# Both products of the first network as seven block products, the norm's division behind the second product

## The edit

Second product: now also seven block products per macro of two halves (sums over 8 tiles, 2 tiles of outputs each), in the order P7, P1, P2, P6, P5, P3, P4. The sums of blocks of w2 are made once, in the last macro of the first stage (8 passes over 128x1024, and four blocks of w2 are split there or, as REST_LO_AT says, during the first macro of the second stage). The sums of blocks of h are made on VectorE for every macro (t_step: 20 passes over 128x768), and the high and low parts are now those of seven blocks of 8 tiles instead of four (28 pairs of tiles per macro where there were 16). The ring has four pairs of tiles. Of h, C11 and C12 are stored with the relu applied, C21 and C22 without it, as before; theirs is applied where they are read.

Norm: g_ln is multiplied into w1 by GpSimd at the start; 1/std isn't applied to x any more. The variance comes from three small matmuls per half (24 large ones for means and variances become 12), goes through memory, is turned into 1/std once for all tokens, and multiplies the sums of the second product (scale_sum) before x is added (add_x). The sums over groups and squares are all on VectorE now, none on GpSimd.

Around these: in the first stage the block product P3 of the block before runs after P7 instead of before it, P6 before P2, and the plan of attention and norm is shifted; a few matmuls on the identity are added ahead of the first product (warm); seven groups of attention instead of six come before or within the first pass; w_in is loaded and split at the end of the second stage, by ScalarE and VectorE instead of GpSimd.

```diff
+ORDER = (P7, P1, P2, P6, P5, P3, P4)
+PLACE = {p: i for i, p in enumerate(ORDER)}
...
-    def scale_half(eng, m, half):
-        eng.wait_ge(rstd_done, m * 2 + half + 1)
-        for k in range(KC):
-            mul = nc.vector.scalar_tensor_tensor(xn[:, half, k, :], xn[:, half, k, :], g_sb[:, k:k + 1], rstd[:, :],
-                                          ALU.mult, ALU.mult)
-        mul.then_inc(xn_done[half], 1)
...
+    def ring_free(eng, m, p, sub):
+        n = m * NB + PLACE[p]
+        if sub == SUBS - 1:
+            eng.wait_ge(down_done, n * 2)
+        else:
+            eng.wait_ge(d_sub_done, n * (SUBS - 1) + sub - SUBS + 2)
...
+            def weight_scaled(f, blocks):
+                for block in blocks:
+                    k = 2 if block in (RAW_A12, RAW_A22) else 0
+                    raw = w1_raw[f][:, 1, block, :].rearrange("p (k n) -> p k n", n=P)
+                    nc.gpsimd.tensor_tensor(raw, raw, g_sb[:, k:k + 2].unsqueeze(2).to_broadcast([P, 2, P]),
+                                            ALU.mult).then_inc(w1_scaled, 1)
...
+            def variance(h):
+                pe.wait_ge(sqsum_done, h + 1)
+                need(pe, var_kept, h)
+                for i in range(GH):
+                    mm = nc.tensor.matmul(ps_var(i), ln_sq[:, group_cols(i)], mean_col[:, :], start=True, stop=True)
+                mm.then_inc(var_done, 1)
...
+            def bank_free(m, p, d):
+                if p == P7:
+                    need(pe, d21_added, m * 2 - 1 + d)
+                elif p == P1:
+                    need(pe, scaled, m * 4 - 3)
+                elif p == P2:
+                    pe.wait_ge(d1_copied, m * 2 + d + 1)
+                elif p == P5:
+                    pe.wait_ge(du2_copied, m * 2 + d + 1)
+                elif p == P3:
+                    pe.wait_ge(d22_added, m * 2 + d + 1)
+                elif p == P4:
+                    pe.wait_ge(d7_copied, m * 2 + d + 1)
+            def down_product(m, p):
+                i = PLACE[p]
+                half = KP // 2
+                for c in range(2):
+                    for d in range(2):
+                        if c == 0:
+                            bank_free(m, p, d)
+                        for k in range(half):
+                            kt, sub, cols = c * half + k, c * 2 + k // 2, slice(d * P, (d + 1) * P)
+                            if d == 0 and k % 2 == 0:
+                                pe.wait_ge(hl_done, m * (NB * SUBS) + i * SUBS + sub + 1)
+                            first, last = kt == 0 and p in (P7, P1), kt == KP - 1
+                            mm = split_product(down_bank(p, d), w2h[p][:, kt, cols], w2l[p][:, kt, cols],
+                                               hh[sub % RING][:, k % 2, :], hl[sub % RING][:, k % 2, :], first, last, True)
+                            if last:
+                                mm.then_inc(down_done, 1)
+                            elif d == 1 and k % 2 == 1:
+                                mm.then_inc(d_sub_done, 1)
+            def down(m):
+                for p in ORDER:
+                    down_product(m, p)
...
+                to = hh[sub % RING][:, :, :]
+                tiles = slice(2 * sub, 2 * sub + 2)
+                if p in (P7, P6):
+                    nc.scalar.copy(to, h_raw[sub % RING][:, :, :]).then_inc(hh_done, 1)
+                elif p in (P2, P3):
+                    nc.scalar.activation(to, (h_b21 if p == P2 else h_b22)[:, tiles, :], ACT.Relu).then_inc(hh_done, 1)
+                else:
+                    nc.scalar.copy(to, {P1: h_b11, P5: h_b12, P4: h_b21}[p][:, tiles, :]).then_inc(hh_done, 1)
...
+            def add_d22(m):
+                for d in range(2):
+                    dve.wait_ge(down_done, down_count(m, P5, d))
+                    dve.wait_ge(d7_copied, m * 2 + d + 1)
+                    nc.vector.tensor_tensor(d_p7[:, d, :], down_bank(P5, d), d_p7[:, d, :], ALU.add).then_inc(d22_added, 1)
+            def add_d21(m):
+                for d in range(2):
+                    dve.wait_ge(down_done, down_count(m, P4, d))
+                    dve.wait_ge(du2_copied, m * 2 + d + 1)
+                    nc.vector.tensor_tensor(d_u2[:, d, :], down_bank(P4, d), d_u2[:, d, :], ALU.add).then_inc(d21_added, 1)
...
+            def scale_sum(m, c):
+                if c == C11:
+                    dve.wait_ge(down_done, down_count(m, P2))
+                    dve.wait_ge(r_in[0], m * 16 + 16)
+                    mul = nc.vector.tensor_tensor(d_tmp[:, :, :], down_banks(BK_DA), wide_r(r_a), ALU.mult)
+                elif c == C22:
+                    dve.wait_ge(d22_added, m * 2 + 2)
+                    dve.wait_ge(r_in[1], m * 16 + 16)
+                    mul = nc.vector.tensor_tensor(d_p7[:, :, :], d_p7[:, :, :], wide_r(r_b), ALU.mult)
+                elif c == C12:
+                    dve.wait_ge(down_done, down_count(m, P3))
+                    mul = nc.vector.tensor_tensor(d_tmp[:, :, :], down_banks(BK_DB), wide_r(r_b), ALU.mult)
+                else:
+                    dve.wait_ge(d21_added, m * 2 + 2)
+                    mul = nc.vector.tensor_tensor(d_u2[:, :, :], d_u2[:, :, :], wide_r(r_a), ALU.mult)
+                mul.then_inc(scaled, 1)
...
+                nc.vector.tensor_tensor(x_res[slot][:, :, :], x_res[slot][:, :, :], source[:, :, :],
+                                        ALU.add).then_inc(x2_done, 1)
...
+            def down(m, begun=False, kept=True):
+                for p in ORDER:
+                    for c in range(2):
+                        subs = (2 * c, 2 * c + 1)
+                        for sub in subs:
+                            if p in (P7, P1, P6) and not (begun and p == P7 and c == 0):
+                                t_step(m, p, sub)
+                        for sub in subs:
+                            if not (begun and p == P7 and c == 0):
+                                hidden_lo(m, p, sub)
+                        for sub in subs:
+                            if p in (P2, P5):
+                                t_step(m, p, sub)
+                        if p == P7 and c == 0 and kept:
+                            add_d21(m - 1)
+                        if p == P1 and kept:
+                            scale_sum(m - 1, C21) if c == 0 else add_x(m - 1, C21)
+                        if p == P3 and c == 0:
+                            add_d22(m)
+                        if p == P3 and c == 1:
+                            scale_sum(m, C11)
+                            add_x(m, C11)
+                            scale_sum(m, C22)
+                            add_x(m, C22)
+                        if p == P4 and c == 1:
+                            scale_sum(m, C12)
+                            add_x(m, C12)
+                        if begun and (PLACE[p], c) in REST_LO_AT:
+                            for part in range(PARTS):
+                                w2_lo(REST_LO_AT[PLACE[p], c], part)
...
+            add_d21(NM - 1)
+            scale_sum(NM - 1, C21)
+            add_x(NM - 1, C21)
+            for k in range(KC):
+                dve.wait_ge(wih_done, k + 1)
+                nc.vector.tensor_tensor(wil[:, k, :], wi_raw[:, k, :], wih[:, k, :].bitcast(F32),
+                                        ALU.subtract).then_inc(wil_done, 1)
...
+REST_LO_AT = {(0, 0): P2, (0, 1): P6, (2, 0): P5, (3, 0): P3, (5, 0): P4}
...
+            def t_step(m, p, sub):
+                n, tiles = m * (5 * SUBS), slice(2 * sub, 2 * sub + 2)
+                b11, b12, b21, b22 = (b[:, tiles, :] for b in (h_b11, h_b12, h_b21, h_b22))
+                ring = h_raw[sub % RING][:, :, :]
+                if p in (P7, P6):
+                    if is_first(m) and p == P7:
+                        dve.wait_ge((p1_done, p7_done, p6_done, c11_done)[sub], NM * FP)
+                    else:
+                        ring_free(dve, m, p, sub)
+                if p == P7:
+                    dve.wait_ge(b12_in, m * 16 + 16)
+                    dve.wait_ge(b22_in, m * 16 + 16)
+                    nc.vector.scalar_tensor_tensor(ring, b22, 0.0, b12, ALU.max, ALU.subtract).then_inc(t_done, 1)
+                elif p == P1:
+                    dve.wait_ge(b11_in, m * 16 + 16)
+                    dve.wait_ge(t_done, n + sub + 1)
+                    nc.vector.tensor_tensor(b12, b12, b11, ALU.subtract).then_inc(t_done, 1)
+                elif p == P2:
+                    dve.wait_ge(t_done, n + SUBS + sub + 1)
+                    dve.wait_ge(hl_done, m * (NB * SUBS) + PLACE[P2] * SUBS + sub + 1)
+                    nc.vector.scalar_tensor_tensor(b21, b21, 0.0, b12, ALU.max, ALU.add).then_inc(t_done, 1)
+                elif p == P6:
+                    dve.wait_ge(t_done, n + SUBS + sub + 1)
+                    nc.vector.scalar_tensor_tensor(ring, b22, 0.0, b12, ALU.max, ALU.subtract).then_inc(t_done, 1)
+                else:
+                    dve.wait_ge(t_done, n + 2 * SUBS + sub + 1)
```

(186 more changed lines are left out.)

891 lines of the change are left out of this document (459 added, 432 removed).

## What the kernel has to compute

```python
# attention in chunks of 64 over (8, 8, 576, 64), float32; x = its output, (8, 576, 512)
mu = np.mean(x, axis=-1, keepdims=True)
var = np.mean((x - mu) ** 2, axis=-1, keepdims=True)
xn = (x - mu) / np.sqrt(var + 1e-06) * g_ln
x = x + np.maximum(xn @ w_ch1, 0.0) @ w_ch2      # the first network: 512 -> 2048 -> 512
h = np.maximum(x @ w_in, 0.0)                    # the second network: 512 -> 1024
...
return h * gate @ w_out                          # gate: sigmoid of a convolution of 3 taps
```

## The kernel as it stood

| | |
|---|---|
| median of three runs | 1399.42 us (1398.4 to 1402.36) |
| the profiled execution, its own time | 1400.2 us |
| its span in the profile | 1398.1 us |
| TensorE matmul (PE) busy | 1281.0 us, 92% |
| VectorE (DVE) busy | 731.8 us, 52% |
| ScalarE (ACT) busy | 505.3 us, 36% |
| GpSimd (POOL) busy | 160.0 us, 11% |
| second stage, first to last matmul | 580.3 to 981.4 us |

### Profiler output for the unedited kernel

One profiled execution on the slowest core, in us unless ns is written; L12 is line 12 of the kernel. 1 busy time (PEld: TensorE's weight loads), 2 busy tenths in 40 slices (PEclk: granted clock), 3 DMA queues, 4 the chain that ended last, 5 costly groups with the idle time before them and its releaser, 6 DMA issues.

```text
span 1398.1 us, 23437 instructions
## 1 busy us (share of the span) xinstructions
PE 1281.0 (92%) x9264; PEld 1217.8 (87%) x9264; DVE 731.8 (52%) x1045; ACT 505.3 (36%) x805; POOL 160.0 (11%) x202
## 2 busy tenths in 40 slices
PE   5568879899999987899999999999899999999999
PEld 4457778888889887899999999999889899899997
DVE  6755866767476451432232222323785666576561
ACT  2444445555555542321221212212542333243230
POOL 4724212020202000050000000000510000000000
PEclk7779989999999999999999999999989999999999
DMA  7015434353544236633333333341301011111001
GB/s 301 24 68 174 148 125 178 130 190 112 191 152 170 111 145 222 257 136 135 136 135 135 135 135 135 135 169 38 136 9 57 23 56 56 40 39 56 38 16 53
DMA packets 64121, 164.41 MB, mean 118 GB/s; under 512 B 6208, under 2 KB 36928, under 8 KB 62528
## 3 DMA queue, kind: packets, MB, share of 16 engines
q1 hardware_dynamic: 64064, 163.62, 31.6%
HBM read 97.53 MB, written 66.06 MB: 117 GB/s over the span
## 4 chain that ended last, share of the span: by engine, by line
PE 58%; DVE 4%; DMA 2%; ACT 0%; issue 0%; SPq 0%; DVEq 0%; ACTq 0%
PE ps L594 20%; PE ps L595 19%; PE ps L596 19%; DMA h_scratch<-h_out 2%; DVE conv L1374 1%; DVE gl L1385 1%; DVE conv L1380 1%; DVE y_second L1360 0%; DVE tt L1203 0%; SPq L444 0%; DVE w2l L1284 0%; DVE h_out L1218 0%; DVE h_out L1211 0%; DVE conv L1368 0%; ACT L1104 0%
## 5 line engine op out<-in xcount | busy, mean ns | idle before, releaser
L594 PE MATMUL ps<-tt,w1s 128*128 128x384 f32 x688 | 244.3, 355 | 46.8 <-DVE tt L1203 19.2
L594 PE MATMUL ps<-hh,w2h 128*128 128x384 f32 x768 | 257.6, 335 | 2.4 <-DVE hl L1334 2.4
L595 PE MATMUL ps<-hl,w2h 128*128 128x384 f32 x768 | 257.5, 335 | 0.0
L596 PE MATMUL ps<-hh,w2l 128*128 128x384 f32 x768 | 257.4, 335 | 0.0
L1334 DVE SCALAR_TENSOR_TENSOR hl<-h_in,hh 128x768 fp32r<-128x768 f32 x96 | 93.5, 975 | 285.2 <-ACT hh L1064 285.2
L595 PE MATMUL ps<-tt,w1s 128*128 128x384 f32 x688 | 237.1, 345 | 0.0
L596 PE MATMUL ps<-tt,w1s 128*128 128x384 f32 x688 | 236.9, 344 | 0.0
L1064 ACT ACTIVATE hh<-h_in 128x768 fp32r<-128x768 f32 x96 | 81.3, 848 | 315.1 <-PE ps L596 315.1
L594 PEld LDWEIGHTS ps<-tt,w1s 128*128 128x128 f32 x688 | 134.2, 195 | 55.2 <-issue 19.8
L594 PEld LDWEIGHTS ps<-hh,w2h 128*128 128x128 f32 x768 | 145.0, 189 | 2.7 <-issue 2.7
L595 PEld LDWEIGHTS ps<-hl,w2h 128*128 128x128 f32 x768 | 144.9, 189 | 0.0
(11 more groups left out here) (111 smaller groups left out, 2134.0 us busy)
## 6 DMA issues: line engine op xcount, KB each, us to landing
h_scratch<-h_out SPq DMA_DIRECT2D x192, 192.0 KB, 1.8
h_in<-h_scratch SPq DMA_DIRECT2D x12, 3072.0 KB, 9.6
qk_sb<-in_qk SPq DMA_DIRECT2D x31, 512.0 KB, 3.8
x_scratch<-x_new SPq DMA_DIRECT2D x12, 768.0 KB, 3.8
x_res<-x_scratch SPq DMA_DIRECT2D x12, 768.0 KB, 4.1
x_scratch<-x_res SPq DMA_DIRECT2D x12, 768.0 KB, 3.7
y_raw<-x_scratch SPq DMA_DIRECT2D x8, 1152.0 KB, 5.5
out<-o_sb SPq DMA_DIRECT2D x36, 256.0 KB, 2.0
```

The source lines that it names most:

```text
L594: nc.tensor.matmul(o, wh, xh, start=first, stop=False, skip_group_check=onto)
L595: nc.tensor.matmul(o, wh, xl, start=False, stop=False, skip_group_check=onto)
L596: return nc.tensor.matmul(o, wl, xh, start=False, stop=last, skip_group_check=onto)
```

## On the chip

Change in run time: -4.6%.

The kernel after the change took 1335.24 us (median of three, 1333.17 to 1336.29) against 1399.42 us before: 64.2 us less, a ratio of 0.9535 with a 95% interval of [0.9506, 0.9564]. Its profiled execution took 1333.17 us and has a span of 1331.3 us, 66.8 us less than that of before.

The account below looks back on a forecast made before the run. The prediction took TensorE to bound the second stage, with VectorE some 3 us per macro behind. Its terms summed as 1399.4 - 49.7 + 9 - 15 + 7 = 1350.7 us, stated as 1350 us, range 1333 to 1369.

Parts of the forecast that it names:

- Matmuls, minus 49.7 us: Second stage: 2016 matmuls instead of 2304, at 172.7 ns each, take away 49.7 us, all on the path.
- VectorE's new work in the second stage, plus 9 us: Second stage: VectorE's 55 us per macro stall TensorE 0.5 to 1.5 us per macro, 4 us in the first.
- The first stage, minus 15 us: First stage: about 13 us of TensorE's waits for tt, ln_lo and u_sb come back, plus 2 us from fewer means.
- Fewer means, minus 2 us: First stage: 12 large matmuls for means go, at 172.7 ns each, saving 2 us.
- In front of the second network, plus 7 us: End of second stage: w_in is split behind the last adds, four passes of 128x1024 and smaller ones, about 7 us lost.
- The way to a slower kernel: Second stage: passes don't overlap ring-slot waits, each product costs 7.8 plus 2.1 us; about 1421 us; slower given 0.04.

## Afterwards

### Why the prediction was right in direction and range, and 15 us too cautious

**The main cause.** Two things made the kernel faster. The second product has 288 matmuls fewer, 172.7 ns each, in a stage that TensorE alone bounds: with these matmuls left out of the kernel before and nothing else changed, it took 1347.2 instead of 1398.4 us, 51.2 us less. And VectorE no longer computes the reciprocal and the scaling by 1/std and g_ln in the first stage: with these passes, and the wait for the variance ahead of them, left out of the kernel before, it took 1368.6 instead of 1398.4 us, 29.8 us less. Together that is 81 us; the change gives 64.2, since it also pays for work that it adds: 3 us in the second stage, 8 us in front of the second network, and about 5 us in the first stage. The last three are differences of single traces, good to some 4 us.

The forecast was 1350 us, 49 less than before; the measured 1335.2 us lie 2 us inside the lower end of its range. Two of its terms were right, and the two that missed (VectorE's new work and the first stage) both missed to the same side.

**Matmuls, minus 49.7 us: right.** The step multiplied a count by the distance of two matmuls in a full stretch. The second stage of the kernel with the smaller count took 351.9 instead of 401.7 us, 49.8 us less.

**VectorE's new work in the second stage, plus 9 us: right in kind, too large; it measured 3.0 us.** The prediction put 0.5 to 1.5 us of stall on each macro and 4 us on the first. The stage took 354.9 us, against 351.9 us of the old kernel with as few matmuls. The first macro took 63.4 us, 5 us more than the others; each other one took 58.3 us where 336 matmuls need 58.0, so the stall that was allowed for them did not come. The 55 us per macro of VectorE's passes were right as a sum of durations (60 passes, 55.6 us), but passes that follow each other without a wait overlap at their ends (starts 0.87 us apart, durations 0.95 us), and VectorE was busy for 52.0 us. That the slack is small all the same was shown by adding seven passes per macro: a macro then took 60.0 us, with VectorE busy for 57.6.

**The first stage, minus 15 us: the step that missed; it measured minus 27.3 us.** It read three waits of TensorE (for tt, u_sb and ln_lo, 43.6 us in all) and took 13 us of them as what would come back, without a reason for the share. The waits were the right ones, and the share was too small: with the division left out of the old kernel, those for tt and u_sb fell from 33.3 to 8.3 us, that for ln_lo stayed (11.5 us, before 10.3), and the stage became 32.6 us shorter. The division's work is 60 us of VectorE's time, a reciprocal (12 passes of 2.5 us) and the scaling (48 passes of 0.68 us), and whatever VectorE and ScalarE had queued behind it came late as well: softmax, copies of TensorE's sums, the sums of h. The clock moved with it only in part. Over macros 2 to 4 the granted clock was 0.96 before and 0.99 both in the new kernel and in the old one without the division. Over the first 80 us it was 0.74, against 0.95 over the 68.6 us after; but it was 0.75 there without the division, and 0.90 with the division's passes put back into the new kernel, so that most of this rise is not the division's. In the first macro the clock was even lower after, 0.82 against 0.89.

That it was this work, and not the new order, the matmuls on the identity or the new plan of attention, was shown from both sides, with TensorE's instructions as they were each time. Left out of the old kernel together with the wait for the variance, the first stage ended at 547.2 instead of 579.8 us. Put back into the new one as passes that wait for no variance and feed nothing, they made it 35.2 us slower (1370.4 us), and its first stage ended at 588.9 instead of 552.5 us.

**Fewer means, minus 2 us, a term of the same step: this did not come.** The prediction took 12 matmuls off. A mean is two matmuls, so 24 large ones went (48 before, 24 after); but 36 small ones for the variance came (72 records, 9.9 us of TensorE), and TensorE's time for means and variances is 19 us in both kernels. The 53 matmuls on the identity, another 15.9 us of TensorE, the prediction did not count at all.

**The other parts of the first stage: not worked out ahead, and not neutral.** The old kernel without the division ended this stage 5.3 us earlier than the new kernel; with the division's passes in both, the old one ended it 9.1 us earlier (579.8 against 588.9 us). Both differences are of single traces, and two traces of one and the same first stage differed by 3.8 us. Where the 5.3 us lie, the traces show: TensorE was busy for 485.8 us in the new kernel and for 465.8 us in the old one without the division, 20.0 us more, and idle for 14.7 us less. So the new order did remove waits (those for softmax's probT and prob were 38.6 us in the old kernel, 33.8 without the division, 3.1 in the new one), and TensorE's own work filled the room: the matmuls on the identity, the small ones for the variance, and a first macro at a granted clock of 0.82 instead of 0.90. VectorE, which now makes the sums over groups and squares that GpSimd had made, was busy for 337.9 us against 302.0. Which of these costs how much was not tried.

**In front of the second network, plus 7 us: right.** VectorE adds, scales and adds the last sum, then splits w_in in four passes of 128x1024 (4.6 us); TensorE waits 7.9 us for it. Over the 20 us from the start of that wait the granted clock was 0.83, over the 20 us behind them 0.87, and the third stage still took 0.7 us less than before.

**The way to a slower kernel** (each block product costing its passes plus a slot of the ring, 1421 us) did not come: VectorE's idle time in the ring proved usable, and macros of 58.3 us leave no room for a slot per product.

### What to carry to other kernels

Price a removed instruction by the engine's whole queue and not only by the waits that name its output: 60 us of passes on an engine that was 52% busy were worth 30 us, because evictions of the bounding engine stood behind them (25 us of it came back as waits for tt and u_sb, neither of which the removed passes write). A saving in the count of matmuls is worth its full count only while every engine beside TensorE stays under the shorter stretch; here VectorE went to 52 of 58 us, so the next such step would not be free. A positive factor per row passes unchanged through a product and through relu, so 1/std could move behind both, to a stage with room on VectorE: that is a cheap way to clear a crowded stage. Waits that go do not add up to time: where the new order took 30 us of waits for softmax away, other work took their place.

### What the runs showed of the hardware that was not expected

**Code that does nothing useful moved the time of a loop that comes later.** Without the 53 matmuls on the identity the kernel after took 14.6 us more, 10.8 of them in macros 2 to 4, which run the same instructions; with 212 semaphore increments in their place those macros were back within 1.7 us. In macros 2 and 3 TensorE's waits for nothing that the profile shows were 8.7 us without them, 3.5 us with them and 3.9 us with the increments. So what lies ahead of a loop can move its time; whether by its number of instructions, by the time at which the loop begins or by something else was not found.

**The clock at the start.** Over the 67.6 us before its first macro the kernel without the identity matmuls had a granted clock of 0.92, the kernel after 0.95, the kernel before 0.74 over its 80 us. Each is a mean of stretches at the two levels (1.2 and 2.4 GHz). So most of the rise against before does not come from those matmuls, and little of it from the division: without it the kernel before had 0.75 over its 74.1 us, and with its passes put back the kernel after had 0.90 over 73.8 us. What is left is the new order of the start, which was not tried alone. The Trainium skill, "TensorE: Matmul & The Clock Gate", Part 1, says that activity releases a throttle and is no boost: by that, 53 small matmuls more should raise the clock a little, and the traces agree with 0.95 against 0.92.

**VectorE beside a busy GpSimd.** Instructions of the low parts of x in the trace after, shortest, median and longest in ns:

```profile
L1440 DVE TENSOR_TENSOR tt<-xn,tt x30: 948/952/2318, 37.9 to 480.7; 128x768 fp32r<-128x768 f32 x30
```

The 2318 ns fall at 67 us, where GpSimd was busy for 19.2 of 20 us. Of the 42 passes of this line (30 on xn and 12 on t) the five that ran between 67 and 84 us, beside a busy GpSimd, took 1366 to 2318 ns, and the 35 from 164 us on, where GpSimd did nothing, 948 to 959 ns. A reciprocal, which has one input, was not slowed: in the kernel with the division's passes put back one began at 68.9 us, beside a busy GpSimd, and all twelve took the same.

```profile
L1424 DVE RECIPROCAL aux<-ones x12: 2541/2544/2547, 37.0 to 496.3; 128x384 f32<-128x384 f32 x12
```

The Trainium skill, "GPSIMD Engine Reference", section 1, says that GpSimd shares its interfaces to the on-chip memory with VectorE and contends with VectorE's instructions that have two inputs there. This pass has two, and the trace agrees: 2.4 times its median beside a busy GpSimd.
